# Gate logits from high and low parts, behind the next batch's first product group

### Which function is being tuned?

```python
# attention: batch 4, heads 8, seq 576, head_dim 64 -> x: (4, 576, 512)
h = gelu(x @ w_in)                      # 512 -> 1024
u, v = h[..., :512], h[..., 512:]
v_n = (v - mean) / sqrt(var + 1e-6) * g_ln
v_s = einsum('ts,bsd->btd', w_sg, v_n) + b_sg[None, :, None]
x = x + (u * v_s) @ w_out               # called x2 in the kernel
# experts: E = 8, 512 -> 1024 -> 512
logits = einsum('bsd,de->bse', x, w_gate)
local_gate = 1 / (1 + exp(-einsum('bsd,de->bse', x, w_local)))
# per batch, in order of s: e = argmax(logits) if s == 0 or local_gate < 0.5, else the e before
# p = softmax(logits)
out[b, s] = p[e] * (relu(x[b, s] @ w1[e]) @ w2[e])
```

### What was edited?

The gate weights are split once into a high part (columns 0 to 8) and a low part (columns 9 to 17) of one fp32r tile `wgate_hl`. For each batch ScalarE makes the high parts of `x2T` and VectorE the low ones, each in 8 pieces. `x2T_h` takes the place of `xT`, `x2T_l` that of `vn_l`. The logits of a half batch are then 4 matmuls of `x2T_h` against all 18 columns and 4 of `x2T_l` against the 9 high columns, into one bank. The sum of the two column groups is taken when the turned logits are copied out, now by a reduction. The products for batch b stand behind the first group of `vees(b + 1)`; the row turns and the turn of the logits stay in `tokens`. In the last batch the first half's logits stand behind the seventh of the eight groups of `project`, and the second half's behind the first two row turns. The expert loads signal three semaphores by place and not eight by expert.

```diff
@@ -65,6 +65,7 @@
         ident_bf = sb("ident_bf", [P, P], BF16)
         mask_bf = sb("mask_bf", [P, P], BF16)
         wgate = sb("wgate", [P, KT, E + 1], F32)
+        wgate_hl = sb("wgate_hl", [P, KT, 2 * (E + 1)], F32R)
         gcol = sb("gcol", [P, KT], F32)
         logit = sb("logit", [P, B, ST, E + 1], F32)
         slots = sb("slots", [P, NSLOT, 2], F32)
@@ -98,6 +99,9 @@
         win_raw = pr("win_raw", [P, KT, FF2], F32)
         wout_raw = pr("wout_raw", [P, KT, DM], F32)
         raws.close()
+        same_place = ExitStack()
+        x2T_h = tensors(same_place)("x2T_h", [P, PAIRS, S], F32R)
+        same_place.close()
         xT = fb("xT", [P, PAIRS, S], F32)
         win_h = fb("win_h", [P, KT, FF2], F32R)
         win_l = fb("win_l", [P, KT, FF2], F32R)
@@ -151,12 +155,13 @@
         same_place.close()
         g_l = mb("g_l", [P, KT, S], F32R)
         x2T = mb("x2T", [P, KT, S], F32)
+        x2T_l = vn_l[:, :, :].rearrange("p a n -> p (a n)")[:, 0:KT * S].rearrange("p (k n) -> p k n", k=KT)
         x2 = mb("x2", [P, ST, DM], F32)
         bsg = mb("bsg", [P, S], F32)
         stats = mb("stats", [P, ST, 6], F32)
         mv = mb("mv", [P, ST, 2], F32)
         rstd = mb("rstd", [P, ST], F32)
-        logT = mb("logT", [E + 1, SP], F32)
+        logT = mb("logT", [2 * (E + 1), SP], F32)
         moe1.close()
         front.close()
 
@@ -303,6 +308,9 @@
         gl_done = sem("gl_done")
         proj_mm = sem("proj_mm")
         proj_out = sem("proj_out")
+        gate_split = sem("gate_split")
+        x2_high = sem("x2_high")
+        x2_low = sem("x2_low")
         logits_mm = sem("logits_mm")
         logT_done = sem("logT_done")
         logits_turned = sem("logits_turned")
@@ -319,7 +327,7 @@
         place_turned = sem("place_turned")
         steered = sem("steered")
         slots_summed = sem("slots_summed")
-        expert_in = [sem(f"expert_in{e}") for e in range(E)]
+        expert_in = [sem(f"expert_in{u}") for u in range(LOWS)]
         experts_ready = sem("experts_ready")
         gid_done = sem("gid_done")
         sid_done = sem("sid_done")
@@ -991,6 +999,10 @@
             with sp.Fori(0, B) as b:
                 store_x2(b)
 
+        def high_x2(b, m, cols):
+
+            return x2T_h[:, bass.ds(b * KT + m, 1), cols].rearrange("p a n -> p (a n)")
+
         @block.scalar
         def _(act):
             act.wait_ge(x_left[0], PAIRS)
@@ -1021,11 +1033,17 @@
                     act.wait_ge(gated, 2 * KT * b + n + 1)
                     nc.scalar.copy(g_h[:, n % KT, halves[n // KT]], uT[:, n % KT, halves[n // KT]]).then_inc(gh_done, 1)
 
+            def x2_highs(b):
+                for n in range(2 * KT):
+                    m, cols = n % KT, halves[n // KT]
+                    act.wait_ge(proj_out, 2 * KT * b + n + 1)
+                    nc.scalar.copy(high_x2(b, m, cols), x2T[:, m, cols]).then_inc(x2_high, 1)
+
             def tokens_out(b):
 
                 for n in range(2):
                     act.wait_ge(logits_mm, 2 * b + n + 1)
-                    nc.scalar.copy(logT[:, halves[n]], obank[0:E + 1, n, 0:HALF]).then_inc(logT_done, 1)
+                    nc.scalar.copy(logT[:, halves[n]], obank[0:2 * (E + 1), n, 0:HALF]).then_inc(logT_done, 1)
                 act.wait_ge(x2_stored, 16 * (FROM + 2 * b))
                 stand_alone(act)
                 for m in range(ST):
@@ -1034,15 +1052,19 @@
                     nc.scalar.copy(x2[0:r, m, :], tbank[0:r, m % 2, :]).then_inc(x2_out, 1)
 
             act.sem_inc(x2_out, FROM)
+            act.wait_ge(misc_in, 48)
+            nc.scalar.copy(wgate_hl[:, :, 0:E + 1], wgate[:, :, :]).then_inc(gate_split, 1)
             x_high(0)
             gelus(0)
             with act.Fori(0, B - 1) as b:
                 act.wait_ge(vu_mm, VU * (b + 1))
                 x_high(b + 1)
                 gated_high(b)
+                x2_highs(b)
                 gelus(b + 1)
                 tokens_out(b)
             gated_high(B - 1)
+            x2_highs(B - 1)
             tokens_out(B - 1)
 
         @block.vector
@@ -1104,6 +1126,11 @@
                         gate_low(b, n - 1)
                 gate_low(b, 2 * KT - 1)
 
+            def x2_rest(b, n):
+                m, cols = n % KT, halves[n // KT]
+                dve.wait_ge(x2_high, 2 * KT * b + n + 1)
+                nc.vector.tensor_sub(x2T_l[:, m, cols], x2T[:, m, cols], high_x2(b, m, cols).bitcast(F32)).then_inc(x2_low, 1)
+
             def residuals(b):
                 for n in range(2 * KT):
                     m, cols = n % KT, halves[n // KT]
@@ -1111,18 +1138,24 @@
                     xt = xT[:, bass.ds(b * KT + m, 1), cols].rearrange("p a n -> p (a n)")
                     nc.vector.tensor_tensor(x2T[:, m, cols], sbank[:, (PROJ + n) % 4, 0:HALF], xt,
                                             ALU.add).then_inc(proj_out, 1)
+                    if n >= 1:
+                        x2_rest(b, n - 1)
+                x2_rest(b, 2 * KT - 1)
 
             def logits_out(b):
                 dve.wait_ge(logits_turned, b + 1)
                 dst = logit[:, bass.ds(b, 1), :, :].rearrange("p b t e -> p (b t) e")
-                src = obank[:, 0, 0:16 * ST].rearrange("p (t e) -> p t e", e=16)
-                nc.vector.tensor_copy(dst, src[:, :, 0:E + 1]).then_inc(logits_left, 1)
+                src = obank[:, 0, 0:2 * (E + 1) * ST].rearrange("p (t h e) -> p t e h", h=2, e=E + 1)
+                nc.vector.tensor_reduce(dst, src, AX_X, ALU.add).then_inc(logits_left, 1)
 
             dve.sem_inc(logits_left, FROM)
             x_low(0)
             dve.wait_ge(misc_in, 48)
             dve.wait_ge(bsg_in, 16)
             norms(0)
+            dve.wait_ge(gate_split, 1)
+            nc.vector.tensor_sub(wgate_hl[:, :, E + 1:2 * (E + 1)], wgate[:, :, :],
+                                 wgate_hl[:, :, 0:E + 1].bitcast(F32)).then_inc(gate_split, 1)
             with dve.Fori(0, B - 1) as b:
                 x_low(b + 1)
                 gates(b)
@@ -1150,7 +1183,7 @@
                 if not (isinstance(value, int) and value <= 0):
                     pe.wait_ge(what, value)
 
-            def vees(b, step, first=False):
+            def vees(b, step, first=False, behind_first=()):
                 for m in range(ST):
                     if m in (0, HALF // P):
                         pe.wait_ge(xl_done, 2 * b + (1 if m == 0 else 2))
@@ -1158,6 +1191,9 @@
                         free(VEE + m, step)
                     split_product(sbank[:, (VEE + m) % 4, :], [(x_h, x_l, win_h, win_l)] * KT,
                                   slice(P * m, P * (m + 1)), slice(FF, FF2)).then_inc(vu_mm, 1)
+                    if m == 0:
+                        for n in behind_first:
+                            logits(b - 1, n)
                 for n in range(2 * KT):
                     free(YOU + n, step)
                     m = n % KT
@@ -1173,7 +1209,7 @@
                     split_product(sbank[:, (MIX + n) % 4, 0:HALF], [(vn_h, vn_l, wsg_h, wsg_l)] * ST,
                                   slice(P * m, P * (m + 1)), halves[n // KT]).then_inc(mixed_mm, 1)
 
-            def project(b):
+            def project(b, last=False):
                 for n in range(2 * KT):
                     if n % KT == 0:
                         pe.wait_ge(gl_done, 2 * KT * b + n + KT)
@@ -1181,34 +1217,48 @@
                     m = n % KT
                     split_product(sbank[:, (PROJ + n) % 4, 0:HALF], [(wout_h, wout_l, g_h, g_l)] * KT,
                                   slice(P * m, P * (m + 1)), halves[n // KT]).then_inc(proj_mm, 1)
-
-            def tokens(b):
-
-                pe.wait_ge(proj_out, 2 * KT * (b + 1))
-                pe.wait_ge(logits_left, FROM + b)
-                for n in range(2):
-                    for kk in range(KT):
-                        mm = nc.tensor.matmul(obank[0:E + 1, n, 0:HALF], wgate[:, kk, :], x2T[:, kk, halves[n]],
-                                              start=(kk == 0), stop=(kk == KT - 1))
-                    mm.then_inc(logits_mm, 1)
-                for m in range(ST):
-                    pe.wait_ge(x2_out, FROM + ST * b + max(m - 1, 0))
-                    r = rows_of[m]
-                    if r < P:
-                        stand_alone(pe)
-                    for kk in range(KT):
-                        mm = nc.tensor.transpose(tbank[0:r, m % 2, P * kk:P * (kk + 1)],
-                                                 x2T[:, kk, P * m:P * m + r], ident[:, :])
-                    mm.then_inc(x2_turned, 1)
-                    if m == 1:
-                        turn_logits(b)
+                    if last and n == 2 * KT - 2:
+                        logits(b, 0)
+
+            def logits(b, n):
+
+                pe.wait_ge(x2_low, 2 * KT * b + KT * (n + 1))
+                if n == 0:
+                    pe.wait_ge(logits_left, FROM + b)
+                for kk in range(KT):
```

(46 more changed lines are left out.)

### What did one profiled run look like?

The page is one execution under the profiler, slowest core; times in us unless marked ns, Lnnn a source line. Parts: engine busy times, 40 slices in busy tenths (PEclk is TensorE's granted clock), DMA queues, the critical chain, the costliest instruction groups (busy, mean ns, idle before and its releaser), DMA issues.

```text
span 805.0 us, 15675 instructions
## 1 busy us (share of the span) xinstructions
PE 756.1 (94%) x5035; PEld 651.2 (81%) x5036; DVE 460.2 (57%) x1018; ACT 346.2 (43%) x750; POOL 200.0 (25%) x374
## 2 busy tenths in 40 slices
PE   4699999999799999999999998799999999999993
PEld 2598888888688988987988978588888888887872
DVE  7689989998526425524523537657273673646221
ACT  2478777877525035125115123335243353343110
POOL 4268988655310000000000000212112122121121
PEclk9899999999999999999999998999999999999997
DMA  6734234422000001001001029706263462511110
GB/s 161 227 71 91 68 76 93 92 66 54 25 1 1 1 1 60 0 0 59 0 0 39 20 64 387 284 31 245 61 236 107 175 254 87 189 41 34 37 39 25
DMA packets 80926, 70.45 MB, mean 88 GB/s; under 512 B 61352, under 2 KB 61352, under 8 KB 80842
## 3 DMA queue, kind: packets, MB, share of 16 engines
q1 hardware_dynamic: 76874, 58.52, 23.3%
q0 software_dynamic: 4000, 11.28, 4.2%
HBM read 59.72 MB, written 11.90 MB: 89 GB/s over the span
## 4 chain that ended last, share of the span: by engine, by line
PE 88%; DVE 4%; SPq 3%; issue 1%; DMA 1%; ACT 1%; POOL 0%; POOLq 0%; ACTq 0%; DVEq 0%
PE sbank L1143 28%; PE sbank L1754 11%; PE sbank L1756 10%; PE sbank L1755 10%; PE tbank L780 5%; PE sbank L809 3%; PE sbank L810 3%; PE obank L853 3%; PE obank L780 3%; PE obank L1191 2%; PE obank L859 2%; PE tbank L1739 1%; SPq L407 1%; PE tbank L1779 1%; PE obank L1779 1%
## 5 line engine op out<-in xcount | busy, mean ns | idle before, releaser
L1534 POOL COPY gid<-slots 128x1 int32 (+1 forms) x25 | 7.3, 293 | 285.6 <-DVE slots L1420 277.9
L1754 PE MATMUL sbank<-w_high,xsT_h 128*128 x184 | 75.6, 411 | 2.2 <-DVE xsT_l L1675 1.7
L1546 POOL DMA_INDIRECT out_dram<-y,sid x22 | 22.3, 1014 | 211.1 <-DVE y L1715 211.1
L1245 DVE TENSOR_TENSOR w_low<-w_low,w_high (+1 forms) x64 | 74.0, 1219 | 0.4 <-ACT w_high L1615 0.3
L1756 PE MATMUL sbank<-w_low,xsT_h 128*128 x184 | 72.4, 394 | 0.0
L1755 PE MATMUL sbank<-w_high,xsT_l 128*128 x184 | 72.3, 393 | 0.0
L584 ACT ACTIVATE probs<-sbank,nmax 128x128 f32<-128x128 f32 (+3 forms) x128 | 67.4, 534 | 10.9 <-DVE nmax L687 10.7
L1754 PE MATMUL sbank<-w_high,hidT_h 128*128 x176 | 70.9, 403 | 0.2
L809 PE MATMUL sbank<-k,q 128*128 128x256 f32 (+1 forms) x192 | 68.9, 371 | 1.0 <-ACT probs L584 1.0
L1615 ACT CAST w_high<-w_low (+1 forms) x64 | 62.3, 1053 | 16.9 <-SPq L1499 16.9
L1756 PE MATMUL sbank<-w_low,hidT_h 128*128 x176 | 68.9, 391 | 0.0
(11 more groups left out here) (254 smaller groups left out, 1951.2 us busy)
## 6 DMA issues: line engine op xcount, KB each, us to landing
w_low<-in_moe_w_dram SPq DMA_DIRECT2D x16, 2048.0 KB, 13.7
k_raw<-in_k_dram SPq DMA_DIRECT2D x32, 128.0 KB, 2.5
q_raw<-in_q_dram SPq DMA_DIRECT2D x32, 128.0 KB, 2.5
v_raw<-in_v_dram SPq DMA_DIRECT2D x32, 128.0 KB, 2.3
x_dram<-x SPq DMA_DIRECT2D x4, 1024.0 KB, 4.4
win_raw<-in_moe_w_in_dram SPq DMA_DIRECT2D x1, 2048.0 KB, 8.3
wsg_raw<-in_moe_w_sg_dram SPq DMA_DIRECT2D x1, 1152.0 KB, 6.2
wout_raw<-in_moe_w_out_dram SPq DMA_DIRECT2D x1, 1024.0 KB, 10.9
```

What stands on the lines that cost most here:

```text
L1245: nc.vector.tensor_sub(w, w.bitcast(F32), piece(w_high, high_place, i).bitcast(F32)).then_inc(wlow_done, 1)
L1754: nc.tensor.matmul(dst, xh, wh, start=first, stop=False)
```

### What were the times without the change?

| | |
|---|---|
| median of 3 runs | 807.6 us (807.12 to 807.78) |
| profiled execution, its own time | 806.77 us |
| span of that execution's trace | 805.0 us |
| PE busy | 756.1 us (94%) |
| DVE busy | 460.2 us (57%) |
| ACT busy | 346.2 us (43%) |
| chain that ended last, PE's share | 88% |
| chain, logits' products L1191 | 2% |
| granted clock, mean | 0.982 |

### Faster or slower?

Run time stayed within half a per cent, down by 0.23%.

The changed kernel takes 805.3 us (median of 8 runs, 804.23 to 806.86) against 807.18 us (8 runs, 806.51 to 807.85) for the kernel before in the same set of runs. The ratio is 0.9977, 95% interval 0.9967 to 0.9988: faster by 1.9 us. The forecast was 804.2 us, with 802.9 to 805.9 as its range.

The account below looks back on a forecast made before the run. TensorE was taken to bound the gated block, so PE time saved there is span saved unless it returns as a wait. Middle batches 2.3 + last batch 1.3 - gate split 0.3 = 3.3 us, giving 804.2 us, range 802.9 to 805.9.

Parts of the forecast that it names:

- narrow products run at the full split rate: Logits of a middle batch: 16 fp32r matmuls of 288 columns at 0.133 us each, 2.1 us in place of 3.98.
- the feared 0.249 us: Rival: fp32r products of 18 or 9 columns keep the old pace, 1.9 us more in each of four batches, 811.8 us; slower 0.04.
- the products would not wait in the middle batches: Last high and low parts are ready about 1.5 us after the last projection, covered by the next batch's first group.
- much of the gain is given back in the tail: Middle-batch tail: much of 1.9 us given back; everything after the logits' copies moves up about 2.8 us, net 0.7 to 0.8.
- The last batch: First half's logits delay the projection's end by 1.05 us; then 6.3 us against 8.6 before; gain 1.3 us.
- The 0.3 us forecast for splitting the gate weights: Ahead of the first batch: splitting the gate weights and its ScalarE copy cost about 0.3 us.
- Routing and experts only move earlier: Behind the last batch: routing and experts start earlier, with no term of their own in the 3.3 us sum.
- The gain of the middle batches: Three middle batches: 2.8 less 2.1, or 0.7 to 0.8 us each, 2.3 us in all.

Follow-up runs that it names:

- the two first traces: The first trace each of the kernel before (807.18 us, 8 runs) and of the changed kernel (805.3 us, 8 runs), taken ahead of the follow-up experiments.
- all eight traces: Three traces of the kernel before, two of the changed kernel, two of its variants, one of the kernel before with only the place of its logits moved.
- a third trace of the kernel before: From the two repeats of the kernel before, nothing edited: 806.3 us (10 runs, ratio 0.9993 beside the same kernel) and 806.35 us (1 run).
- Its second trace: The changed kernel once more, nothing edited: 805.43 us (12 runs) against 806.86 us for the kernel before, ratio 0.9981.

### Why the prediction came out on the right side, and what it mis-sized

**The main cause of the gain is the cheaper product.** Per middle batch the nine logits took 3.98 us as float32 products and take 2.10 us as fp32r ones of high and low parts. With the cheap products put back behind all of the next batch's first stage, the kernel took 802.33 us against 805.43 for the changed kernel and 806.86 for the one before. With the new place alone and float32 products it took 809.22 us. So over three middle batches the products bring 5.6 to 5.9 us (1.88 us of product time each; from the last split product to the next mix, 5.66 us in place of 7.61 where only the products are new), and the place takes back 2.5 to 2.9 us (0.83 us per batch in float32, 0.95 us in the split form).

**The forecast that narrow products run at the full split rate was right.** 18 columns or 9, 16 matmuls took 2.10 us, 0.131 each, as wide ones do; the feared 0.249 us did not come. In this kernel a float32 product of 288 columns is two records of 0.249 us, so 0.498 us. The Trainium skill, "FP8 and Floating Point Precision", section "TensorE Precision Notes", says that true FP32 goes through the array in four passes (both halves of one operand times both of the other). The trace agrees: 0.498 / 0.131 is 3.8.

**That the products would not wait in the middle batches was right.** In the trace of the changed kernel they follow the first product group of the next batch's first stage without a gap.

**That much of the gain is given back in the tail, between a batch's last split product and the next mix, was right, and mis-sized.** The prediction took 0.7 to 0.8 us per middle batch as net; the traces show 1.05 to 1.15, so 1.0 us more over the three. The tail shrank by 3.16 us (from 7.61 to 4.45) and not 2.8, because ScalarE's row copies start at 311.72, directly behind those of the logits. Why there is a loss at all: behind the last product of the batch the turns stand alone, and the turn of the logits must wait for two copies, which ScalarE makes only after its last cast of the norms (310.63). Where logits of 2.1 us stood in that place, they filled this very wait: 5.66 us in all against 6.55.

**The last batch was right:** 1.3 us less were forecast and 1.2 measured. There the first half's logits stand inside the last projection and delay its end by 1.05 us, as reckoned. The second half's wait for the row of residual, cast and subtraction (467.75 to 469.22), which the two row turns cover in part. The 0.3 us forecast for splitting the gate weights came too, as a longer wait ahead of the first mix (30.42 us against 30.10 from the first product on).

**The step that failed is "Routing and experts only move earlier", and with it the tacit claim that the clock stays.** Routing did start 3.0 us earlier (at 474.06 in place of 477.07 us), and the first gathered tokens landed 2.9 us earlier, but what followed took 1.0 us longer, and a stretch of low clock cost 1.5 us ahead of it. With three middle batches like the two clean ones (3 x 1.1 us), the last batch (1.2) and the longer first wait (0.3 lost) the gain would be 4.2 us; the medians show 1.9 in one set of runs and 1.4 in the other. In the two first traces two things took the rest; the other executions behind the medians have no traces, so for them it is not shown.

- A stretch of 3.4 us at 1.2 GHz behind the first mix's start costs 1.53 us (33.16 us for 228 products against 31.63). It was in both traces of the changed kernel and in none of the three of the kernel before. It needs neither the gate weights' split nor the longer wait: with that split made early, the wait was 1.92 us as before and the clock fell all the same (the kernel took 805.04 us); with only the place moved and no split it fell too. Where the clock falls also shifts with nothing edited: the 156 products of the block's first stage took 28.2 us in two traces of the kernel before and 29.47 us in the third, for a longer half-clock stretch at their start. No run here shows what decides it, nor whether the change has a part in it. The Trainium skill, "TensorE: Matmul & The Clock Gate", section "What's actually happening", says that the window in which the gate watches TensorE runs freely and does not start anew with the kernel. By that rule equal waits can end either way. The runs here bear that out as far as 1.92 us of waiting went with 2.4 GHz in three traces and with 1.2 GHz in two.
- Behind routing TensorE waits for the first gathered tokens, and these landed 26.0 to 26.2 us after the first expert load was issued in all eight traces. From the load of ScalarE's table to the first expert product the changed kernel took 0.35 us more (32.7 us against 32.4); that lies within the repeats, as a third trace of the kernel before took 32.8 us. From that product on it took 296.2 us against 295.6. Here its clock stayed low longer: over the first 10 us the granted clock was 0.78, against 0.84 in the kernel before. Its second trace had 0.76 and 296.3 us, the other two of the kernel before 0.83 and 0.84, with 295.6 and 295.7 us. The kernel before with only the place of its logits moved had 0.79 and 296.3 us, and cheap products put back in the old place 0.82 and 295.8 us. So the 0.65 us goes with the clock; why it stays low longer there is not shown.

That the time fell inside the range is in part luck. The gain of the middle batches was put 1.0 us too low, which made up for some of the 2.5 us that the clock and the stages behind routing took. Of the gain, 3.3 us were forecast and 1.9 measured.

Sum over the two first traces: -0.4 + 0.3 + 0.5 - 1.15 - 1.05 - 1.2 + 0.35 + 0.65 = -2.0 us, the difference of the spans. The -0.4 is the time ahead of the gated block, where three traces of the kernel before differ by 2.2 us.

### What carries over to other kernels?

Price a move apart from a cheaper form: here the cheaper form gained about 1.9 us a batch and the move lost 0.9 of it, and together they looked like one modest success. Work that stands where another engine is being waited for costs less than it shows; before it is moved under a full stage, ask what will stand in that wait instead. A gain of a few microseconds in a program that waits for TensorE's operands must be read with the granted clock of each stretch, since one 3.4 us stretch at half clock was worth 1.5 us here.

### What did the runs show of the hardware?

- fp32r matmuls with 18 or with 9 stationary columns ran at the rate of 128: 0.131 us for 288 moving columns.
- A stretch of 3.4 us at 1.2 GHz came in five of eight traces behind a wait of about 2 us (1.92 to 2.40 us). With 1.92 us of waiting it came in two traces and stayed away in three.
- Routing's own speed was hidden in two traces of the kernel before: 1.5 us more or less of its TensorE time (6.21 against 4.71 us) left the landing of the first gathered rows at 26.0 us after the start of the expert loads. Whether the gather queues behind those loads was not tried.
- Repeats of one kernel differ by several microseconds (802.42 to 807.91 us for the changed one), and part of that is ahead of the gated block: its first product started between 219.2 and 221.4 us in three traces of the kernel before, and at 221.0 and 223.0 us in two of the changed one. Part goes with the clock: of 25 executions of the kernel before, the five with the lowest mean granted clock (0.973 to 0.976) took 807.5 to 808.1 us and the two with the highest (0.986) 805.0 and 805.1 us.
